# Moving the second pair of a batch ahead of the norm and fold of the batch before it, at two of three seams

## Chip, cores and metric

The kernel runs on one core of a Trainium2 chip. The metric is the device time in microseconds of one execution; lower is better. Before the change the median of three runs is 1578.78 us (1577.32 to 1579.91).

## What is computed

Three stages, one after the other, all in float32: attention with a top-32 mask in each row, a block that adds the real part of a 2-D Fourier transform and then an MLP behind a layer norm, and a second MLP behind a layer norm with a gain.

```python
batch, n_heads, seq, head_dim = 4, 8, 576, 64          # attention
scores = scale * np.matmul(q, k.transpose(0, 1, 3, 2))
kth = np.partition(scores, -32, axis=-1)[..., -32:-31]
scores = np.where(scores >= kth, scores, -1e9)
attn = np.exp(scores - max); attn = attn / (sum + 1e-9); x = attn @ v    # to (4, 576, 512)

X = np.fft.fft(np.fft.fft(x, axis=1), axis=2)          # first block
u = x + np.real(X)
x = u + np.maximum(norm(u) @ w_ch1, 0) @ w_ch2         # 512 -> 2048 -> 512

x = x + np.maximum((norm(x) * g) @ w_ch1, 0) @ w_ch2   # second block
```

## The kernel before, in words

The program is written out by hand, one instruction list for each engine, with semaphores between them; each engine works through its own list in the order of the code. So a list is also a queue, and the order of the code around a seam is what the change touches.

**Attention tiles.** A batch has 36 attention tiles (`NT`) of 128 rows by 576 keys, taken as 18 pairs. For one pair, VectorE's `pair` (L812) finds the 32 largest of each row in four rounds of `max` (L823) and `match_replace` (L835), writes the negated maximum after the first `max` (L830, `nmx`), and at the end multiplies the exponentials by the mask (L842). ScalarE copies scores out of PSUM into the four-deep ring `sc` (`scores_out`, L656), computes the exponentials into `ex` (`exps`, L662, which waits for `nmx`), copies the transposed probabilities `pT` (`probs_out`, L669), and brings a tile pair's output home as `xT` (L682) and `xr` (L691). TensorE transposes the masked probabilities (`probs_T`, L447), makes the scores of four tiles further on (`scores`, L427), multiplies by the values (`values`, L469) and transposes back (`values_back`, L477, into `XB`). One such round of TensorE and ScalarE is a `slot`.

**Two batches at once.** `body(ba, bm)` has the attention of batch `ba` and the first MLP block of batch `bm = ba - 1`. It is called as `body(0, None)`, `body(1, 0)`, `body(2, 1)`, `body(3, 2)`, `body(None, 3)`. In slots 4 to 35 TensorE does one of the 32 MLP units of batch `bm` (L495 into `Hp`, L510 into `Ac`) beside each attention tile. The place where one body ends and the next begins is a seam; "first seam" is that between `body(0, None)` and `body(1, 0)`, "fourth seam" that before `body(None, 3)`.

**The work of a seam.** When the last tile of a batch is home in `xr`, VectorE's `norm_fold` (L846: L850 to L871) divides by the row sums and folds the batch into even and odd parts for the transform. It first waits for the last `xr` copy. `resid` (L915) adds the second half of the MLP output in `Ac` to `u`; it waits (`s_m2`) for all MLP units of the batch before. TensorE does slots 0 and 1 of the new batch, then `dft_tokens` (L523, L530; it waits for fold and residual), called the token transform below, slots 2 and 3, then `dft_width` (L543, L547), called the width transform. ScalarE copies the token transform into `aT` (L699) between slots 1 and 2. VectorE's `combine` (L874, first instruction L886) waits for the first columns of the width transform; behind it come the layer norm and TensorE's transposes (L556), and only then the fourth pair and the first MLP unit.

VectorE's list at the end of one body and the head of the next is, before the change:

```python
                if ba is not None and ba + 1 < B:
                    pair(ba + 1, 0)
                if ba is not None:
                    norm_fold(ba)
                if bm is not None:
                    dve.wait_ge(s_m2, NU * (bm + 1))
                    resid(group_chunks(1), ...)
                # next body
                    pair(ba, 1)
                    pair(ba, 2)
                # combine(bm, 0) ...
```

ScalarE's list in slots 0 and 1 leaves the exponentials of the second pair out of slot 0 and does them behind slot 1, whose last copy (`x_back`, L691) waits for the norm.

Of the kernel before, what the change touches and what calls it, by code (L numbers as in the profile page):

```python
# [5 lines left out]
B, H, S, D = 4, 8, 576, 64  # L6
# [8 lines left out]
NT = NHP * TPP  # L15
# [22 lines left out]
def width(c):  # L38

    return P if c < CF else TAIL  # L40
# [47 lines left out]
def build(nc, q, k, v, g2, w_raw, seq_t, wid_t, alt_t, w_split, x1, out):  # L88
# [4 lines left out]
    with ctx:  # L93
# [130 lines left out]
        def cols(c):  # L224

            return slice(c * P, c * P + width(c))
# [419 lines left out]
        def _(act):  # L646
# [11 lines left out]
            def exps(b, i):  # L658
                act.wait_ge(s_negmax, NT // 2 * b + i // 2 + 1)
                if b > 0 or i >= RING:  # L660
                    act.wait_ge(s_pT_ps, NT * b + i + 1 - RING)
                nc.scalar.activation(ex[:, i % RING, 0:S], sc[:, i % RING, :], ACT.Exp, bias=nmx[:, i % RING:i % RING + 1],  # L662
                                     scale=1.0 / np.sqrt(D)).then_inc(s_exp, 1)
# [76 lines left out]
            def slot(ba, bm, i):  # L740
                if ba is not None:
                    probs_out(ba, i)
                    if NT * ba + i + RING < NT * B:
                        scores_out(*divmod(NT * ba + i + RING, NT))
                n = NU * bm + i - LEAD if bm is not None and i >= LEAD else None
                if ba is not None and i % 2 == 0 and NT * ba + i + 2 < NT * B and not (bm is not None and i == 0):
                    exps(*divmod(NT * ba + i + 2, NT))
                    exps(*divmod(NT * ba + i + 3, NT))
                if n is not None:
                    gc = gcols((i - LEAD) // KF)  # L750
                    relu_out(gc.stop - gc.start, n)
                if ba is not None:
                    x_out(ba, i)
                if bm is None and i < KF:
                    weights_high(i)
                if n is not None:
                    if n >= UP:
                        w2_high(n)
                        w1_high(n + 2)
                    if ba is None and i - LEAD >= KF:  # L760
                        un_group(0, (i - LEAD) % KF)
                if ba is not None:
                    x_back(ba, i)

            def body(ba, bm):
                if bm is None:
                    for i in range(RING):
                        scores_out(ba, i)
                    exps(ba, 0)
                    exps(ba, 1)  # L770
                elif ba is None:
                    w1_high(UP)
                    w1_high(UP + 1)
                if ba is not None:
                    slot(ba, bm, 0)
                    slot(ba, bm, 1)
                if bm is not None:
                    if ba is not None:
                        exps(ba, 2)
                        exps(ba, 3)  # L780
                    for m in range(4):
                        aT_out(bm, m)
                if ba is not None:
                    slot(ba, bm, 2)
                    slot(ba, bm, 3)
                if bm is not None:
                    for c in range(C):

                        un_out(uh[:, :, cols(c)], C * bm + c, width(c), (s_h_ps, NU * bm) if c == 0 else None)
                for i in range(LEAD, NT):  # L790
                    slot(ba, bm, i)
# [19 lines left out]
        def _(dve):  # L811
            def pair(b, n):  # L812

                tiles = (2 * n, 2 * n + 1)
                t0, k0 = 4 * NT * b + 8 * n, 3 * NT * b + 6 * n
                for r in range(ROUNDS):
                    for a, i in enumerate(tiles):
                        if r == 0:
                            dve.wait_ge(s_sc_sb, NT * b + (i + 1 if tile_of(i)[1] == CF else tiles[1] + 1))
                        else:  # L820
                            dve.wait_ge(s_struck, k0 + 2 * (r - 1) + a + 1)
                        src = sc[:, i % RING, :] if r == 0 else wk[:, a, :]
                        nc.vector.max(top[:, i % RING, r, :], src).then_inc(s_top, 1)  # L823
                    if r + 1 == ROUNDS:
                        break
                    if r == 0:

                        lo = tiles[0] % RING
                        dve.wait_ge(s_top, t0 + 2)
                        nc.vector.tensor_scalar(nmx[:, lo:lo + 2], top[:, lo:lo + 2, 0, 0], -1.0 / np.sqrt(D), None,  # L830
                                                ALU.mult).then_inc(s_negmax, 1)
                    for a, i in enumerate(tiles):
                        dve.wait_ge(s_top, t0 + 2 * r + a + 1)
                        src = sc[:, i % RING, :] if r == 0 else wk[:, a, :]
                        nc.vector.match_replace(out=wk[:, a, :], in_to_replace=top[:, i % RING, r, :], in_values=src,  # L835
                                                imm_value=STRUCK).then_inc(s_struck, 1)
                for a, i in enumerate(tiles):
                    dve.wait_ge(s_exp, NT * b + i + 1)
                    dve.wait_ge(s_top, t0 + 2 * (ROUNDS - 1) + a + 1)
                    hp, c, head = tile_of(i)  # L840
                    total = None if c == CF else dsum[:, b % 2, c, 2 * hp + head:2 * hp + head + 1]
                    nc.vector.scalar_tensor_tensor(out=ex[:, i % RING, 0:S], in0=sc[:, i % RING, :],  # L842
                                                   scalar=top[:, i % RING, ROUNDS - 1, 7:8], in1=ex[:, i % RING, 0:S],
                                                   op0=ALU.is_ge, op1=ALU.mult, accum_out=total).then_inc(s_masked, 1)
# [119 lines left out]
            def body(ba, bm):  # L964
                if bm is None:
                    pair(ba, 0)
                if ba is None:
                    split_w1_low(UP)
                    split_w1_low(UP + 1)
                if ba is not None:  # L970
                    pair(ba, 1)
                    pair(ba, 2)
                if bm is not None:
                    for j in range(J + 1):
                        if j < J:
                            combine(bm, j)
                            for c in range(2 * j, min(2 * j + 2, C)):
                                stats(u[0:width(c), c, :], c, C * bm + c, width(c))
                        if j >= 1:
                            for c in range(2 * j - 2, min(2 * j, C)):  # L980
                                if c >= 2:
                                    un_low(ul[:, :, cols(c - 2)], uh[:, :, cols(c - 2)], C * bm + c - 2, P)
                                normalise(u[0:width(c), c, :], c, C * bm + c, width(c), c % 2, s_un)
                    for c in range(CF - 1, C):
                        un_low(ul[:, :, cols(c)], uh[:, :, cols(c)], C * bm + c, width(c))
                if ba is None:
                    for j in range(NU):
                        if j == KF + 1:
                            dve.wait_ge(s_m2, NU * bm + KF)
                            resid(group_chunks(0), [width(c) for c in group_chunks(0)], u)  # L990
                        gc = gcols(j // KF)
                        unit(UP + j, gc.stop - gc.start)
                        if j >= KF:
                            next_group(0, j % KF)
                for n in range(3, NT // 2):
                    if ba is not None:
                        pair(ba, n)
                    if bm is not None and ba is not None and n == 11:
                        dve.wait_ge(s_m2, NU * bm + KF)
                        resid(group_chunks(0), [width(c) for c in group_chunks(0)], u)  # L1000
                if ba is not None and ba + 1 < B:
                    pair(ba + 1, 0)
                if ba is not None:
                    norm_fold(ba)
                if bm is not None:
                    dve.wait_ge(s_m2, NU * (bm + 1))
                    resid(group_chunks(1), [width(c) for c in group_chunks(1)], u)
# [61 lines left out]
```

## Time and profile before

| | |
|---|---|
| median of 3 runs | 1578.78 us |
| lowest, highest | 1577.32, 1579.91 us |
| the profiled execution, its own time | 1575.73 us |
| its span in the trace | 1573.9 us |
| TensorE busy | 1363.7 us, 87% |
| VectorE busy | 1224.3 us, 78% |
| ScalarE busy | 629.6 us, 40% |
| granted TensorE clock, mean | 0.916 of full speed |

The page gives the busy time of each engine, the chain of waits that ended last, and the costliest groups of instructions. The timeline gives one line for a run of like instructions: its start, its duration (both in us from the span's start), engine, line of the code, operation, and in brackets how long the engine was idle before it and which engine's instruction released it. A line's "start" is when it begins to run, so the time from one start to the next of different work on a busy engine is what the first work costs.

### The profile page before, as it was taken

The page shows a single profiled execution, that of the slowest core. Times are in us where ns is not written, and L with a number is a line of the kernel's source. Part 1 is how long each engine was busy: PE and PEld are TensorE (multiplying, and loading weights), DVE is VectorE, ACT ScalarE, POOL GpSimd, SP SyncE. Part 2 cuts the span into 40 slices and gives each one's busy share as a digit, 9 for nine tenths or more (in the row PEclk, how much of TensorE's full clock was granted, in tenths as well). Part 3 has the DMA queues.
Part 4 walks back from the last instruction along what each step waited for, and adds up shares of the span by engine and source line. Part 5 has one row for each costly group of instructions (what it writes and reads, how often), then busy time and mean ns, then how long its engine had stood idle before and what let it go on. Part 6 is the DMA issues. An engine that isn't in the chain of part 4 may idle for free.

```text
span 1573.9 us, 22191 instructions
## 1 busy us (share of the span) xinstructions
PE 1363.7 (87%) x7928; PEld 1073.0 (68%) x7928; DVE 1224.3 (78%) x2493; ACT 629.6 (40%) x1223; POOL 171.3 (11%) x233
## 2 busy tenths in 40 slices
PE   4665757898998799898799899599999999999997
PEld 2443433676775577676377677288898989898886
DVE  7999999999897999987999985554655546464543
ACT  3453432454453355344255444043433333343332
POOL 2340000111110111111111111100000000000000
PEclk9656769899999899999899999799999999999999
DMA  5672111265554066455045555054343443434331
GB/s 186 245 264 76 27 32 71 83 220 173 195 174 139 26 212 217 142 187 199 0 157 189 182 174 179 30 194 158 128 146 125 157 148 126 155 121 149 127 134 72
DMA packets 78302, 225.00 MB, mean 143 GB/s; under 512 B 25905, under 2 KB 25905, under 8 KB 76146
## 3 DMA queue, kind: packets, MB, share of 16 engines
q1 hardware_dynamic: 74786, 208.63, 39.3%
q0 software_dynamic: 3408, 14.95, 3.0%
q8 instruction: 65, 1.06, 0.3%
q14 instruction: 43, 0.35, 0.1%
HBM read 196.81 MB, written 26.21 MB: 142 GB/s over the span
## 4 chain that ended last, share of the span: by engine, by line
PE 53%; DVE 40%; issue 5%; ACT 1%; DMA 0%; DVEq 0%; POOL 0%; SPq 0%; ACTq 0%
PE Ac L510 24%; DVE top L823 15%; DVE wk L835 14%; PE Hp L495 13%; PE Sp L495 7%; DVE ex L842 3%; PE Tp L447 2%; PE Sp L427 2%; PE Tp L469 2%; PE Ac L523 1%; PE Tp L556 1%; DVE st L898 1%; DVE xn L855 1%; PE Tp L463 1%; DVE u L915 1%
## 5 line engine op out<-in xcount | busy, mean ns | idle before, releaser
L510 PE MATMUL Ac<-wr,hh 128*128 128x512 f32 x1216 | 387.2, 400 | 0.0
L823 DVE MAX8 top<-wk 128x8 f32<-128x576 f32 x432 | 304.8, 747 | 0.0
L495 PE MATMUL Hp<-uh,wr 128*128 128x256 f32 (+2 forms) x1280 | 294.4, 319 | 0.9 <-DVE ul L910 0.9
L510 PE MATMUL Ac<-wr,hl 128*128 128x512 f32 x608 | 250.0, 411 | 28.2 <-DVE u L915 16.9
L510 PEld LDWEIGHTS Ac<-wr,hh 128*128 128x128 f32 x1216 | 232.3, 191 | 45.8
L495 PEld LDWEIGHTS Hp<-uh,wr 128*128 128x128 f32 x1280 | 215.7, 191 | 43.8 <-issue 37.3
L835 DVE MATCH_REPLACE8 wk<-top,wk 128x576 f32<-128x576 f32 x288 | 211.7, 743 | 0.0
L447 PE MATMUL Tp<-ident,ex 128*128 128x128 f32 x720 | 132.4, 318 | 84.2 <-DVE ex L842 80.0
L495 PE MATMUL Hp<-ul,wr 128*128 128x256 f32 (+2 forms) x640 | 198.2, 310 | 0.0
L447 PEld LDWEIGHTS Tp<-ident,ex 128*128 128x128 f32 x720 | 98.3, 162 | 126.4 <-issue 83.9
L669 ACT ACTIVATE pT<-Tp 128x640 f32<-128x640 f32 x144 | 101.2, 703 | 195.8 <-PE Tp L447 195.7
L510 PEld LDWEIGHTS Ac<-wr,hl 128*128 128x128 f32 x608 | 115.6, 190 | 58.2 <-DVE u L915 17.9
L934 DVE SCALAR_TENSOR_TENSOR hl<-Hp,hh 128x384 fp32r<-128x384 f32 (+2 forms) x64 | 34.1, 533 | 148.1 <-ACT hh L716 148.1
L716 ACT ACTIVATE hh<-Hp 128x256 fp32r<-128x256 f32 (+2 forms) x160 | 69.0, 431 | 185.6 <-PE Hp L495 185.6
L338 POOL TENSOR_TENSOR hl<-hf,hh 128x256 fp32r<-128x256 f32 (+1 forms) x96 | 77.7, 810 | 514.0 <-ACT hh L716 514.0
L842 DVE SCALAR_TENSOR_TENSOR ex<-sc,top,ex 128x576 f32<-128x576 f32 x144 | 125.3, 907 | 0.0
L495 PE MATMUL Sp<-uh,wr 128*128 128x384 f32 (+2 forms) x512 | 125.2, 329 | 0.0
L823 DVE MAX8 top<-sc 128x8 f32<-128x576 f32 x144 | 102.2, 749 | 29.3 <-ACT sc L656 29.3
L427 PE MATMUL Sp<-kT,qT 64*128 64x288 f32 x512 | 116.4, 537 | 8.0 <-DMA kT<-in_k 4.4
L495 PEld LDWEIGHTS Hp<-ul,wr 128*128 128x128 f32 x640 | 122.5, 191 | 0.0
L662 ACT ACTIVATE ex<-sc,nmx 128x576 f32<-128x576 f32 x144 | 103.2, 767 | 16.1 <-DVE nmx L830 15.5
L835 DVE MATCH_REPLACE8 wk<-top,sc 128x576 f32<-128x576 f32 x144 | 105.8, 743 | 0.0
(112 smaller groups left out, 1683.0 us busy)
## 6 DMA issues: line engine op xcount, KB each, us to landing
wr<-w_split SPq DMA_DIRECT2D x192, 512.0 KB, 4.6
wf<-in_weights SPq DMA_DIRECT2D x80, 512.0 KB, 3.2
w_split<-wr SPq DMA_DIRECT2D x16, 1024.0 KB, 6.6
wk<-in_weights SPq DMA_DIRECT2D x32, 512.0 KB, 3.3
xr<-in_weights SPq DMA_DIRECT2D x32, 512.0 KB, 3.2
qT<-in_q SPq DMA_DIRECT2D x16, 288.0 KB, 5.3
kT<-in_k SPq DMA_DIRECT2D x16, 288.0 KB, 5.7
vn<-in_v SPq DMA_DIRECT2D x32, 128.0 KB, 5.3
```

Of the source, the lines that this page charges most:

```text
L338: pool.tensor_tensor(hl[:, n % 2, 0:w], hf[:, n % 2, 0:w], hh[:, n % 2, 0:w].bitcast(f32), ALU.subtract).then_inc(s_hl[0], 1)
L427: last = nc.tensor.matmul(Sp[:, h, 0:HALF], qT[hd, par, c * P:(c + 1) * P], kT[hd, par, n], start=True, stop=True)
L447: last = nc.tensor.transpose(Tp[:, c * P:(c + 1) * P], ex[:, i % RING, c * P:(c + 1) * P], ident[:, :])
L495: last = nc.tensor.matmul(hidden(n)[:, 0:tok.stop - tok.start], a[:, kd * P:(kd + 1) * P], x[:, kd, tok], start=(kd == 0 and j == 0), stop ...
L510: last = nc.tensor.matmul(Ac[:, j, :], a[:, n % 2, j * P:(j + 1) * P], w, start=(f == 0 and m == 0), stop=(f == KF - 1 and m == 2))
L662: nc.scalar.activation(ex[:, i % RING, 0:S], sc[:, i % RING, :], ACT.Exp, bias=nmx[:, i % RING:i % RING + 1], scale=1.0 / np.sqrt(D)).then ...
L669: nc.scalar.activation(pT[:, i % 2, :], Tp[:, 0:C * P], ACT.Copy).then_inc(s_pT_sb, 1)
L716: nc.scalar.activation(hh[:, n % 2, 0:w], hidden(n)[:, 0:w], ACT.Relu).then_inc(s_h_sb, 1)
L823: nc.vector.max(top[:, i % RING, r, :], src).then_inc(s_top, 1)
L835: nc.vector.match_replace(out=wk[:, a, :], in_to_replace=top[:, i % RING, r, :], in_values=src, imm_value=STRUCK).then_inc(s_struck, 1)
L842: nc.vector.scalar_tensor_tensor(out=ex[:, i % RING, 0:S], in0=sc[:, i % RING, :], scalar=top[:, i % RING, ROUNDS - 1, 7:8], in1=ex[:, i % ...
L934: nc.vector.scalar_tensor_tensor(out=hl[:, n % 2, 0:w], in0=hidden(n)[:, 0:w], scalar=0.0, in1=hh[:, n % 2, 0:w].bitcast(f32), op0=ALU.max ...
```

## The change

Two things are done. On VectorE, at the second and third seam, `norm_fold` is taken out of the end of a body and put behind the second pair of the next one; it stays where it was for batches 0 and 3, that is at the first and the fourth seam. On ScalarE, at the first three seams, the exponentials of the second pair are done in slot 0 and not behind slot 1.

```diff
@@ -743,7 +743,7 @@   (ScalarE, slot)
-                if ba is not None and i % 2 == 0 and NT * ba + i + 2 < NT * B and not (bm is not None and i == 0):
+                if ba is not None and i % 2 == 0 and NT * ba + i + 2 < NT * B:
                     exps(*divmod(NT * ba + i + 2, NT))
                     exps(*divmod(NT * ba + i + 3, NT))
@@ -775,9 +775,6 @@   (ScalarE, body)
                 if bm is not None:
-                    if ba is not None:
-                        exps(ba, 2)
-                        exps(ba, 3)
                     for m in range(4):
                         aT_out(bm, m)
@@ -969,6 +966,8 @@   (VectorE, body)
                 if ba is not None:
                     pair(ba, 1)
+                    if ba >= 2:
+                        norm_fold(ba - 1)
                     pair(ba, 2)
@@ -1000,7 +999,7 @@   (VectorE, body)
                 if ba is not None and ba + 1 < B:
                     pair(ba + 1, 0)
-                if ba is not None:
+                if ba in (0, B - 1):
                     norm_fold(ba)
                 if bm is not None:
                     dve.wait_ge(s_m2, NU * (bm + 1))
```

How VectorE's list stands at the second seam, before the change, from the last mask of the new batch's first pair on (`den` and `xn` open the norm, `xf` is the fold's last output, `u<-u,Ac` the residual, `nmx` the maximum of a pair):

```order
386 L842 SCALAR_TENSOR_TENSOR ex,dsum<-sc,top,ex 128x576 [waits s_top,s_exp] x2
387 L850 TENSOR_SCALAR den<-dsum 128x32 [waits s_masked,s_xtail,s_x_sb]
...
390 L855 TENSOR_TENSOR xn<-xr,den 128x2560 [waits s_den]
...
399 L871 TENSOR_TENSOR xf<-xs 128x2x255
400 L915 TENSOR_TENSOR u<-u,Ac 128x512 [waits s_m2]
...
402 L915 TENSOR_TENSOR u<-u,Ac 64x512
403 L823 MAX top<-sc 128x8 [waits s_sc_sb] x2
404 L830 TENSOR_SCALAR nmx<-top 128x2 [waits s_top]
```

And after it (lines of the changed file stand three lower):

```order
386 L839 SCALAR_TENSOR_TENSOR ex,dsum<-sc,top,ex 128x576 [waits s_top,s_exp] x2
387 L912 TENSOR_TENSOR u<-u,Ac 128x512 [waits s_m2]
...
389 L912 TENSOR_TENSOR u<-u,Ac 64x512
390 L820 MAX top<-sc 128x8 [waits s_sc_sb] x2
391 L827 TENSOR_SCALAR nmx<-top 128x2 [waits s_top]
...
398 L839 SCALAR_TENSOR_TENSOR ex,dsum<-sc,top,ex 128x576 [waits s_top,s_exp] x2
399 L847 TENSOR_SCALAR den<-dsum 128x32 [waits s_masked,s_xtail,s_x_sb]
...
402 L852 TENSOR_TENSOR xn<-xr,den 128x2560 [waits s_den]
```

The norm and fold have moved behind the second pair, and the residual, which stood behind them, is now the first instruction behind the first pair.

ScalarE's list at the first seam, slots 0 and 1 of batch 1 (`pT` is the copy of a tile's transposed probabilities, `ex` the exponentials of the second pair, `aT` the token transform). The same five rows move at the second and third seam:

```order
 L669 ACTIVATE pT<-Tp 128x640
 L656 ACTIVATE sc<-Sp 128x2x288
-L669 ACTIVATE pT<-Tp 128x640
-L656 ACTIVATE sc<-Sp 128x2x288
-L682 ACTIVATE xT<-Tp 128x128
-L691 ACTIVATE xr<-Tp 128x2x64
-L662 ACTIVATE ex<-sc,nmx 128x576 x2
+L662 ACTIVATE ex<-sc,nmx 128x576 x2
+L669 ACTIVATE pT<-Tp 128x640
+L656 ACTIVATE sc<-Sp 128x2x288
+L682 ACTIVATE xT<-Tp 128x128
+L691 ACTIVATE xr<-Tp 128x2x64
```

The exponentials now stand ahead of slot 1's four copies. TensorE's, the Pool queue's and SP's lists are unchanged.

## Rows read from the trace of the kernel before

**Rows 1.** The page: busy time and share of each engine, chain that ended last

```profile
PE 1363.7 (87%) x7928; PEld 1073.0 (68%) x7928; DVE 1224.3 (78%) x2493; ACT 629.6 (40%) x1223; POOL 171.3 (11%) x233
...
PE 53%; DVE 40%; issue 5%; ACT 1%; DMA 0%; DVEq 0%; POOL 0%; SPq 0%; ACTq 0%
```

**Rows 2.** Timeline of VectorE, second seam: start, duration, line, operation [idle before, releaser]

```profile
484.74 0.18 DVE L850 TENSOR_SCALAR den<-dsum 128x32 f32<-128x32 f32 x1 [8.31 <-ACT xr L691]
...
492.62 1.87 DVE L915 TENSOR_TENSOR u<-u,Ac 128x512 f32<-128x512 f32 x3
494.41 1.41 DVE L823 MAX8 top<-sc 128x8 f32<-128x576 f32 x2
...
505.73 1.42 DVE L823 MAX8 top<-sc 128x8 f32<-128x576 f32 x2
...
517.05 0.69 DVE L886 TENSOR_TENSOR u<-xn,Ac 128x514 f32<-128x514 f32 x1
```

**Rows 3.** Timeline of TensorE, second seam

```profile
483.59 0.63 PE L510 MATMUL Ac<-wr,hh 128*128 128x512 f32 x2
...
487.54 1.31 PE L469 MATMUL Tp<-pT,vn 128*64 128x128 f32 x20 [0.20 <-ACT pT L669]
...
494.63 6.49 PE L523 MATMUL Ac<-seq,xf 128*128 128x320 f32 x14 [5.09 <-DVE u L915]
...
512.89 0.70 PE L543 MATMUL Ac<-wid,aT 128*128 128x257 f32 x2 [0.43 <-ACT xr L691]
```

**Rows 4.** Timeline of VectorE, third seam

```profile
734.19 0.18 DVE L850 TENSOR_SCALAR den<-dsum 128x32 f32<-128x32 f32 x1 [8.31 <-ACT xr L691]
...
768.33 0.69 DVE L886 TENSOR_TENSOR u<-xn,Ac 128x514 f32<-128x514 f32 x1 [1.75 <-PE Ac L543]
```

**Rows 5.** Timeline of TensorE, third seam

```profile
733.04 0.63 PE L510 MATMUL Ac<-wr,hh 128*128 128x512 f32 x2
...
744.07 8.99 PE L523 MATMUL Ac<-seq,xf 128*128 128x320 f32 x14 [5.08 <-DVE u L915]
...
765.39 0.70 PE L543 MATMUL Ac<-wid,aT 128*128 128x257 f32 x2 [0.43 <-ACT xr L691]
```

**Rows 6.** Timeline of ScalarE, second seam

```profile
476.67 0.65 ACT L656 ACTIVATE sc<-Sp 128x576 f32<-128x576 f32 x1
...
508.37 1.43 ACT L662 ACTIVATE ex<-sc,nmx 128x576 f32<-128x576 f32 x2
```

**Rows 7.** Timeline of VectorE, first seam

```profile
236.07 0.17 DVE L850 TENSOR_SCALAR den<-dsum 128x32 f32<-128x32 f32 x1
...
243.93 1.42 DVE L823 MAX8 top<-sc 128x8 f32<-128x576 f32 x2
...
266.57 0.69 DVE L886 TENSOR_TENSOR u<-xn,Ac 128x514 f32<-128x514 f32 x1
```

**Rows 8.** Timeline of TensorE, first seam

```profile
240.02 1.31 PE L469 MATMUL Tp<-pT,vn 128*64 128x128 f32 x20 [0.20 <-ACT pT L669]
241.70 0.33 PE L477 MATMUL Tp<-ident,xT 128*128 128x128 f32 x1 [0.37 <-ACT xT L682]
244.07 6.42 PE L523 MATMUL Ac<-seq,xf 128*128 128x320 f32 x14 [2.05 <-DVE xf L871]
```

**Rows 9.** Timeline of ScalarE, first seam

```profile
239.17 0.70 ACT L669 ACTIVATE pT<-Tp 128x640 f32<-128x640 f32 x1 [0.36 <-PE Tp L447]
...
246.93 0.41 ACT L699 ACTIVATE aT<-Ac 128x320 f32<-128x320 f32 x1
```

**Rows 10.** Windows: engines' busy us, granted clock (0.87, 0.68), DMA; seams two, three

```profile
494.00:510.00 16.00, 14.59 (x48) 6.49 (x48) 15.93 (x35) 6.07 (x11) 1.15 (x2) 0.87 0.12 42
744.00:760.00 16.00, 15.93 (x39) 6.66 (x39) 15.93 (x36) 3.56 (x7) 1.15 (x2) 0.68 0.11 41
```

**Rows 11.** Timeline of TensorE and VectorE, fourth seam, which has no new batch

```profile
992.59 8.28 PE L523 MATMUL Ac<-seq,xf 128*128 128x320 f32 x14 [10.29 <-DVE u L915]
...
1009.60 0.69 DVE L886 TENSOR_TENSOR u<-xn,Ac 128x514 f32<-128x514 f32 x1 [15.96 <-PE Ac L543]
```

## The prediction

> **What bounds the kernel now.** I read the page first: of the span of 1573.9 us, VectorE is busy 78% and the chain of waits runs 53% through TensorE and 40% through VectorE [rows 1]. So neither engine alone sets the time, and a change at the seams must be judged at the seams. I then read the timeline of VectorE, ScalarE and TensorE around each of the four places where a batch is finished.
>
> At the second seam VectorE stands idle for 8.31 us before the first instruction of the norm, until 484.74, and the releaser is ScalarE's last `xr` copy [rows 2]. TensorE meanwhile is in full work: its last `Ac` matmuls of that batch (L510) start at 483.59 and last 0.63, so they end at 484.22 [rows 3]. The seam then goes: norm and fold, the residual (L915), the second pair of the new batch, its third pair, the first `combine` (L886) at 517.05 [rows 2]. TensorE starts the token transform (L523) at 494.63, right behind the residual. Then come slots 2 and 3 of the new batch and the width transform (L543) at 512.89 [rows 3]. From the start of a width transform to the `combine` that waits for its first columns it takes 768.33 - 765.39 = 2.94 us, read at the third seam, where VectorE did wait for it [rows 4, 5]. At the second seam the columns were ready at 512.89 + 2.94 = 515.83, before VectorE came at 517.05. The way from token transform to `combine` is therefore 515.83 - 494.63 = **21.20 us**, and it lies hidden behind two pairs on VectorE, with only 1.22 us to spare. The change takes one of those two pairs away from this place. That is the whole argument.
>
> **Part 1: VectorE's order at seams two and three.** Nothing is added or removed. Durations, from start to start [rows 2]: norm and fold 492.62 - 484.74 = 7.88; residual 494.41 - 492.62 = 1.79; a pair 505.73 - 494.41 = 11.32; together 20.99. The thing to see is what stands at the head after the first pair: no longer the norm, but the residual, since it closes the old body and the second pair opens the next one. It waits for all `Ac` matmuls of the batch, done at 484.22. The norm waited until 484.74. So the idle stretch is not filled: it shrinks by 0.52 us. The second pair's scores were copied from 476.67 to 477.32 [rows 6] and the pair could run, but it is queued behind the residual.
>
> From 484.22 VectorE does residual, pair, norm and fold: 484.22 + 20.99 = 505.21. Fold to token transform takes 244.07 - 243.93 = 0.14 us at the first seam [rows 7, 8]. So the token transform starts at 505.35 instead of 494.63, 10.7 us later. The third pair (11.32) is the only cover left for the 21.20: `combine` starts at 505.35 + 21.20 = 526.55 instead of 517.05, **+9.50 us**. Third seam, the same way: last `Ac` matmul over at 733.04 + 0.63 = 733.67 [rows 5], token transform at 733.67 + 20.99 + 0.14 = 754.80, `combine` at 776.00 against 768.33 [rows 4], **+7.67**. It is less because VectorE had already waited there.
>
> What else is moved with it: the third pair's two masks need ScalarE's exponentials, which stand behind the four `aT` copies. They started at 508.37, that is 13.74 us after the token transform [rows 6, 3], so now at about 519. The pair's last instructions, the masks, would end at 505.21 + 11.32 = 516.53; they will wait some 5 us for the exponentials, but are over by about 521 to 525, before the columns come; this wait lies inside the other. The stores of the old batch on the Pool queue are released by the residual, which now ends about 8 us sooner: worth nothing, their next reader is `combine`. SP's loads wait for matmuls that keep their order.
>
> **Part 2: ScalarE's order at seams one, two and three.** The exponentials of the second pair move ahead of the second `pT` copy (tile 1). At seams two and three the pair runs before the norm, so they can start at about 487.7, and the `pT` copy behind them is some 3 us late, long before the fold is done: no cost. At the first seam, though, VectorE still does norm and fold first. There ScalarE sits on the exponentials, and the `pT` copy that was done at 239.17 starts only behind them, where today the first `aT` copy starts: 246.93 [rows 9]. From that copy to the end of the `XB` transpose it took 241.70 + 0.33 - 239.17 = 2.86 us [rows 8], and TensorE does this ahead of the token transform. So that starts at 246.93 + 2.86 = 249.79, not 244.07. With 21.20 behind it, `combine` starts at 270.99, against 266.57 [rows 7]: **+4.42 us**, after 1.4 us of slack are eaten.
>
> After `combine` both engines wait for one another up to the third pair's end, so a late `combine` shifts VectorE and TensorE alike. I cost the rest of a batch at nothing either way. The fourth seam keeps its order.
>
> **Part 3: TensorE's clock.** The 14 matmuls of the token transform took 6.49 us after 5.09 idle at the second seam, and 8.99 after 5.08 idle at the third [rows 3, 5]; granted clock 0.87 against 0.68 over 16 us [rows 10], a mix of the two levels, 2.4 and 1.2 GHz. At the fourth, after 10.29 idle, they took 8.28 [rows 11]. So a start at the lower level costs 8.28 - 6.42 = 1.86 us, with 6.42 the first seam's [rows 8]. At the third the whole way to `combine` was 768.33 - 744.07 = 24.26 instead of 21.20 us, a price of 3.06. After the change TensorE has only the 1.31 us of `values` (L469) and a transpose of 0.33 between about 487.5, where `values` starts today [rows 3], and 505.35; at the first seam it idles from 240.02 [rows 8] to 246.93 + 0.85 = 247.78, when it has the late `pT` (0.85 as from 239.17 to 240.02). Both are nearer to the fourth seam's row than to the second's, so I take a low start at all three, at the middle of the two prices, 2.46. The Trainium skill, "TensorE: Matmul & The Clock Gate", section "What's actually happening", states "the default state is throttled, and activity releases the throttle": by that all three seams start low, and the sum lies at 27 to 31; by the second seam's row alone it would be 21.6. The third and fourth seams' rows agree with the page, the second's does not.
>
> **Sum.** At the higher clock: 4.42 + 9.50 + 7.67 = 21.6 us. With a low start at 1.86 each: 27.2; at 3.06 each: 30.8; at 2.46: **29.0 us** slower. The profiled execution took 1575.73 us (beside its span of 1573.9), which gives 1604.7; it is 3.05 below the median of the runs, 1578.78, on which the forecast stands: **1607.8 us**. About 0.2%, 3 us, is what a measurement of this kernel tells from no change.
>
> **Rivals.**
> *A: the pair does fill the idle stretch* (chance 0.04). If the residual did not hold the queue, the pair would run from 477.32 to 488.64, norm and fold to 496.52, residual to 498.31, token transform at 498.45, `combine` at 519.65: +2.60. At the third seam, 249.45 us later (734.19 - 484.74) [rows 4, 2], 769.10 against 768.33: +0.77. With the first seam's 4.42 that is +7.8, 1586.6 us. For it: the scores are there at 477.32. Against: the residual is written ahead of the pair and waits for matmuls that end at 484.22. The Trainium skill, same page, section "Architectural detail: the array is 16× 32×32, not 1× 128×128", calls VectorE's queue a strict FIFO; by that rule the pair can't pass the waiting residual. The trace agrees as far as it goes: VectorE did nothing for 8.31 us, most of it beside ready scores.
> *B: faster* (0.02). Should the idle stretch be filled and the way from token transform to `combine` be no longer than the one pair left, VectorE's own work decides: `combine` at 498.31 + 11.32 = 509.63 instead of 517.05, 7.4 gained, and 759.08 instead of 768.33 at the third seam, 9.3 gained; with the first seam back in its slack that is 16.7 us, 1562.1. The turning point is a way of 11.3 us in place of 21.2. Even at the fourth seam, where slots 2 and 3 don't exist, it takes 1009.60 - 992.59 = 17.01 [rows 11].
> *C: the delay is absorbed before the next seam* (0.03), 1578.8. For it: VectorE has 8.31 us to spare at each end of a batch. Against: it spends them waiting for TensorE, which starts its MLP units only behind the seam and would be just as late.
> *D: my mechanism, clock high throughout* (within the forecast's 0.91, at its lower end): +21.6, 1600.4.
>
> **How the numbers follow.** The forecast and D together hold 0.91. Their own span is 21.6 to 30.8 us above 1578.8, so 1600 to 1610; the lower end goes down by 2 for the scatter and for handoffs taken slightly too long, the upper up by 4, since a low clock that lasts longer than in any row here would add 1 to 2 us at each seam. So 1598 to 1614; A, B and C stay outside, 0.09. Slower: 0.91 + 0.04 = 0.95. Same: 0.03. Faster: 0.02.
>
> **What would show it.** In the profile after: VectorE idle about 7.8 us (8.31 - 0.52) before the residual, released by TensorE's `Ac`, at seams two and three. No wait for `xr` before their norm. Two new waits on VectorE: some 5 us before the third pair's masks, for ScalarE's `ex`, and some 5 before the first `combine`, for TensorE's L543. TensorE idle 13 us before the token transform, which starts near 505 + the first seam's delay. At the first seam, token transform near 250. The prediction is wrong if `combine` follows the third pair without idling, or if the spacing of the first two norms (248.67 today, 484.74 against 236.07 [rows 2, 7]) does not grow by 4 to 8 us.

## The result, and the profile after

The changed kernel takes 1608.97 us (median of 4 runs, 1607.87 to 1609.76) against 1578.67 us before: 30.3 us slower, ratio 1.0192, 95% interval 1.0174 to 1.0209. (Ratios and their intervals are estimates from the executions of both kernels, and a ratio need not be the quotient of the two medians.) The profiled execution took 1609.76 us; its span is 34.0 us longer than the span before (1607.9 against 1573.9).

The page of the changed kernel, the lines that answer to [rows 1]:

```profile
span 1607.9 us, 22191 instructions
...
PE 1372.4 (85%) x7928; PEld 1075.9 (67%) x7928; DVE 1224.4 (76%) x2493; ACT 628.9 (39%) x1223; POOL 172.3 (11%) x233
...
PE 55%; DVE 38%; issue 5%; ACT 1%; DMA 0%; DVEq 0%; POOL 0%; SPq 0%; ACTq 0%
```

VectorE's work is the same to 0.1 us and the instruction counts are equal, so on VectorE the whole 34 us are waiting. TensorE is busy 8.7 us longer with the same number of matmuls.

The second seam on VectorE after the change (compare [rows 2]; lines stand three lower):

```profile
487.70 1.88 DVE L912 TENSOR_TENSOR u<-u,Ac 128x512 f32<-128x512 f32 x3 [7.83 <-PE Ac L510]
489.50 1.41 DVE L820 MAX8 top<-sc 128x8 f32<-128x576 f32 x2
...
500.81 0.18 DVE L847 TENSOR_SCALAR den<-dsum 128x32 f32<-128x32 f32 x1
...
508.68 1.41 DVE L820 MAX8 top<-sc 128x8 f32<-128x576 f32 x2
...
531.64 0.82 DVE L839 SCALAR_TENSOR_TENSOR ex<-sc,top,ex 128x576 f32<-128x576 f32 x1 [13.03 <-ACT ex L662]
...
538.30 0.69 DVE L883 TENSOR_TENSOR u<-xn,Ac 128x514 f32<-128x514 f32 x1 [5.09 <-PE Ac L543]
```

The residual stands at the head of the queue and the idle stretch before it is still 7.83 us. The second pair begins behind it at 489.50, the norm at 500.81, the third pair at 508.68, and `combine` comes after two new waits. TensorE at the same seam (compare [rows 3]):

```profile
487.04 0.62 PE L510 MATMUL Ac<-wr,hh 128*128 128x512 f32 x2
...
493.32 1.44 PE L469 MATMUL Tp<-pT,vn 128*64 128x128 f32 x20 [2.55 <-ACT pT L669]
495.13 0.48 PE L477 MATMUL Tp<-ident,xT 128*128 128x128 f32 x1 [0.37 <-ACT xT L682]
508.82 9.02 PE L523 MATMUL Ac<-seq,xf 128*128 128x320 f32 x14 [13.21 <-DVE xf L868]
517.77 2.29 PE L530 MATMUL Ac<-seq,xs 128*1 128x320 f32 x4
...
530.18 1.33 PE L447 MATMUL Tp<-ident,ex 128*128 128x128 f32 x5
531.44 0.96 PE L427 MATMUL Sp<-kT,qT 64*128 64x288 f32 x4
...
535.37 0.70 PE L543 MATMUL Ac<-wid,aT 128*128 128x257 f32 x2 [0.43 <-ACT xr L691]
```

It idles 13.21 us, then runs at the lower clock level into slot 3. The five transposes of slot 3 take 1.33 us; before the change they took 0.77:

```profile
507.88 0.77 PE L447 MATMUL Tp<-ident,ex 128*128 128x128 f32 x5
```

At the third seam the first row of the token transform is this one:

```profile
776.65 9.02 PE L523 MATMUL Ac<-seq,xf 128*128 128x320 f32 x14 [12.25 <-DVE xf L868]
```

The way from token transform to `combine` is 538.30 - 508.82 = 29.48 us at the second seam and 801.46 - 776.65 = 24.81 us at the third. The granted clock by window, whose columns are the window, then busy us of TensorE, its weight loads, VectorE, ScalarE and Pool, then granted clock, DMA share and GB/s (second seam, third seam, the idle stretch, the work before it):

```profile
508.00:538.00 30.00, 27.87 (x79) 12.85 (x80) 12.15 (x27) 6.12 (x12) 0.00 (x0) 0.60 0.00 1
776.00:801.00 25.00, 22.33 (x79) 10.38 (x80) 11.98 (x26) 6.11 (x12) 0.00 (x0) 0.76 0.00 1
...
496.00:508.00 12.00, 0.00 (x0) 0.00 (x0) 11.90 (x23) 0.28 (x1) 0.00 (x0) 0.50 0.16 63
470.00:487.00 17.00, 17.00 (x115) 13.57 (x112) 9.87 (x23) 6.85 (x15) 2.62 (x3) 1.00 0.44 151
```

VectorE at the first, third and fourth seam (compare [rows 7], [rows 4] and, for `combine`, [rows 11]; the norm of the fourth seam stood at 982.70 before):

```profile
235.80 0.18 DVE L847 TENSOR_SCALAR den<-dsum 128x32 f32<-128x32 f32 x1
...
270.62 0.69 DVE L883 TENSOR_TENSOR u<-xn,Ac 128x514 f32<-128x514 f32 x1 [4.22 <-PE Ac L543]
...
755.53 1.88 DVE L912 TENSOR_TENSOR u<-u,Ac 128x512 f32<-128x512 f32 x3 [7.83 <-PE Ac L510]
...
801.46 0.69 DVE L883 TENSOR_TENSOR u<-xn,Ac 128x514 f32<-128x514 f32 x1 [5.09 <-PE Ac L543]
...
1016.12 0.18 DVE L847 TENSOR_SCALAR den<-dsum 128x32 f32<-128x32 f32 x1 [17.13 <-ACT xr L691]
...
1044.78 0.69 DVE L883 TENSOR_TENSOR u<-xn,Ac 128x514 f32<-128x514 f32 x1 [17.71 <-PE Ac L543]
```

From these rows the 34.0 us can be laid out, seam by seam, as the time to the first `combine`. At the first seam from the norm: 270.62 - 235.80 = 34.82 against 30.50, +4.3. At the second from the last `Ac` matmul: 538.30 - 487.66 = 50.64 against 32.83, +17.8. At the third: 801.46 - 755.49 (0.04 before the residual, as at the second) = 45.97 against 34.66, +11.3. At the fourth, whose order is untouched, from the norm: 28.66 against 26.90, +1.8. All other stretches together are 1.2 us shorter. Such differences occur by themselves: the first norm starts anywhere from 232.36 to 236.07 in the twelve profiled executions of this document, though all the programs are the same up to there.

### The profile page after: what moved, and what is told of

Read it like the earlier page. It is cut to its first block, busy times and chain, and to the rows that moved or that the text cites. A ratio compares the mean times of both kernels' runs of the same rounds, so it can differ in the third digit from the quotient of the medians.

```text
span 1607.9 us, 22191 instructions
## 1 busy us (share of the span) xinstructions
PE 1372.4 (85%) x7928; PEld 1075.9 (67%) x7928; DVE 1224.4 (76%) x2493; ACT 628.9 (39%) x1223; POOL 172.3 (11%) x233
## 4 chain that ended last, share of the span: by engine, by line
PE 55%; DVE 38%; issue 5%; ACT 1%; DMA 0%; DVEq 0%; POOL 0%; SPq 0%; ACTq 0%
PE Ac L510 23%; DVE top L820 14%; DVE wk L832 13%; PE Hp L495 13%; PE Sp L495 7%; DVE ex L839 3%; PE Ac L523 2%; PE Tp L447 2%; PE Tp L469 2%; PE Sp L427 2%; PE Tp L556 1%; DVE st L895 1%; DVE xn L852 1%; PE Ac L530 1%; DVE u L912 1%
## 5 line engine op out<-in xcount | busy, mean ns | idle before, releaser
L469 PE MATMUL Tp<-pT,vn 128*64 128x128 f32 x1280 | 91.9, 294 | 26.7 <-ACT pT L669 26.3
L469 PEld LDWEIGHTS Tp<-pT,vn 128*64 128x64 f32 x1280 | 75.5, 147 | 47.9 <-ACT pT L669 24.2
```

Source lines behind the costliest of these rows:

```text
L469: last = nc.tensor.matmul(OT[h * D:(h + 1) * D, :], vn[:, par, c, h, 0:D], pT[:, h, c * P:(c + 1) * P], start=(c == 0), stop=(c == C - 1))
```

## The experiments

Theory 1 is that of the prediction: the loss is the way from token transform to `combine`, of which one pair covers only 11.3 us, and the rest is the clock. Theory 2: the loss is the idle stretch that stays unfilled because the residual stands before the pair, and with it filled the kernel would be faster than before. All times are medians; the kernel before measured 1578.1 to 1578.7 beside them.

### ScalarE's part of the change alone (e1_scalar_half)

```diff
 (kernel before)
-                if ... and not (bm is not None and i == 0):
+                if ...:
...
-                    if ba is not None:
-                        exps(ba, 2)
-                        exps(ba, 3)
```

> The kernel before with the ScalarE part of the change alone: the exponentials of the second pair stand in slot 0 at seams one to three, VectorE's list is untouched. Theory 1 (what costs is the way from token transform to combine, once it is no longer covered): ScalarE is held until the second pair's maximum at every seam, the late pT copy puts the token transform off by 5.7 us, 1.2 to 1.4 of it slack: +4.4 at the first, +4.4 at the second, +2.6 at the third seam at the higher clock, 11 us in all, and 2 to 3 more for each seam that starts at the lower clock: 1590 to 1599 us. Rival (the ScalarE part is harmless, the loss is VectorE's alone): 1578.7.

Measured 1587.28 us, ratio 1.0063 (1.0048 to 1.0078): 9 us slower than before. The rival falls, and theory 1's range of 1590 to 1599 was missed by 2.7 us: it was too dear. The three seams, profiled, against [rows 7], [rows 2] and [rows 4]:

```profile
268.35 0.69 DVE L883 TENSOR_TENSOR u<-xn,Ac 128x514 f32<-128x514 f32 x1 [4.04 <-PE Ac L543]
...
523.31 0.69 DVE L883 TENSOR_TENSOR u<-xn,Ac 128x514 f32<-128x514 f32 x1 [5.09 <-PE Ac L543]
...
777.27 0.69 DVE L883 TENSOR_TENSOR u<-xn,Ac 128x514 f32<-128x514 f32 x1 [3.85 <-PE Ac L543]
```

With norms at 233.71, 485.82 and 741.04, norm to `combine` grew by 4.1, 5.2 and 2.1 us, near the 4.4, 4.4 and 2.6 at the higher clock. The 2 to 3 us more per seam for the clock did not come. The first 14 matmuls of the token transform took 5.27, 6.27 and 5.01 us, against 8.99 for a set wholly at the lower level. The late `values` and transpose stand directly ahead of them here and took part of the low stretch (at the second seam 2.40 us for 1.31).

### The first seam put back (e2_first_seam_back)

```diff
 (changed kernel, ScalarE)
-                if ... NT * ba + i + 2 < NT * B:
+                if ... NT * ba + i + 2 < NT * B and not (ba == 1 and i == 0):
...
+                    if ba == 1:
+                        exps(ba, 2)
+                        exps(ba, 3)
```

> The change without its ScalarE part at the first seam. Theory 1: the first seam's combine is back behind the third pair, 4.3 us sooner than in the changed kernel, seams two and three unchanged: 1604.7 us, 1.0165 of before. Rival (the first seam has no part in it): 1609.

Measured 1604.62 us (1599.95 to 1608.43), ratio 1.0168 (1.0140 to 1.0196): the difference of the medians is 4.3 us, as theory 1 has it, though the runs scatter over 8.5 us, so that this run alone proves little. The trace shows it: the first `combine` is again right behind the third pair, 30.5 us after the norm (265.26 - 234.74) as before the change.

### The idle stretch filled (e3_idle_filled)

```diff
 (e2, VectorE)
                         norm_fold(ba - 1)
+                        dve.wait_ge(s_m2, NU * (ba - 1))
+                        resid(group_chunks(1), ...)
...
-                if bm is not None:
+                if bm is not None and ba not in (1, 2):
```

> As the run before this, and the residual is put behind norm and fold at seams two and three, so that VectorE can start the second pair in its idle stretch. Theory 1: the pair runs from 477.3, the token transform starts at 498.45 instead of 505.35 (times of the kernel before), but its way of 21.2 us is still longer than the one pair behind it: +2.6 and +0.8 at the higher clock, 2 to 4 more per seam at the lower, 1582 to 1590 us. Theory 2 (the loss is the unfilled idle stretch, the residual at the queue's head is its cause): with it filled the kernel is faster than before by up to 7.4 and 9.3 us, 1562 to 1570.

Measured 1595.0 us (1588.47 to 1596.57), ratio 1.0112 (1.0095 to 1.0129). The idle stretch before the pair is gone and the kernel is still 16.7 us slower than before, where theory 2 had 1562 to 1570. So theory 2 falls as it was put. Filling the stretch brought back 9.6 us (1604.6 to 1595.0); theory 2 needed 35 or more. The median missed theory 1's range of 1582 to 1590 by 5 us. The profile suggests the reason:

```profile
497.85 7.73 PE L523 MATMUL Ac<-seq,xf 128*128 128x320 f32 x14 [8.02 <-DVE u L915]
...
752.11 8.99 PE L523 MATMUL Ac<-seq,xf 128*128 128x320 f32 x14 [8.03 <-DVE u L915]
```

`combine` came at 520.28 and 779.36: ways of 22.4 and 27.3 us in the same program with the same order. What differs is how long the lower clock lasted: the mean granted clock was 0.85 from 497 to 521 and 0.68 from 752 to 780. The four executions agree with it: the one of 1588.47 us had a mean granted clock of 0.916, the three of 1594.89 to 1596.57 had 0.899 to 0.901.

### TensorE kept at work before the token transform (e4_warm_filler)

```diff
 (changed kernel, TensorE, ahead of dft_tokens)
+                    if bm >= 1 and ba is not None:
+                        pe.wait_ge(s_h_sb, NU * bm)
+                        for _ in range(20):
+                            nc.tensor.matmul(Hp[:, 0:SO], ident[:, :], seq[:, 0, 0, :], start=True, stop=True)
```

> The changed kernel, and TensorE does 20 further matmuls of 128x320 into Hp, whose result nobody reads, ahead of the token transform at seams two and three, where it otherwise idles 12 to 13 us. Theory 1 with the clock as its last part: the token transform starts at the same time at the higher clock, and the way to combine goes from 29.5 and 24.8 us back to 21.2: up to 12 us sooner than the changed kernel, 1597 to 1603 us; the 21.6 us of the sum at the higher clock stay. Rival (the slow matmuls at the seams are not what separates 21.6 from 30): 1609.

Measured 1596.32 us, ratio 1.0127 (1.0102 to 1.0152): 12.7 us sooner than the changed kernel, with 40 matmuls more, and 0.7 below the expected range. Second and third seam:

```profile
508.80 4.82 PE L523 MATMUL Ac<-seq,xf 128*128 128x320 f32 x14 [1.31 <-DVE xf L872]
...
530.74 0.69 DVE L887 TENSOR_TENSOR u<-xn,Ac 128x514 f32<-128x514 f32 x1 [7.51 <-PE Ac L543]
...
769.60 4.79 PE L523 MATMUL Ac<-seq,xf 128*128 128x320 f32 x14
...
789.09 0.69 DVE L887 TENSOR_TENSOR u<-xn,Ac 128x514 f32<-128x514 f32 x1 [5.09 <-PE Ac L543]
```

The 14 matmuls take 4.8 us, and the ways are 21.9 and 19.5 us instead of 29.5 and 24.8. So the clock has its share, and a way wholly at the higher level (third seam) is 19.5 us, not the 21.2 that I had taken for it. Not all of the 12.7 us is the filler's work: the fourth seam, which has no filler here, was 3.5 us shorter too in this execution (its way 15.31 us against 18.77).

### The way shortened (e5_short_way), and a step of it alone (e6_early_exp)

```diff
 (e3; e6 has the ScalarE part, e5 both)
 (ScalarE, ahead of the aT copies; left out of slot 2)
+                    elif ba is not None:
+                        exps(ba, 4)
+                        exps(ba, 5)
 (TensorE, at seams two and three; tile_T is probs_T and scores of a slot)
-                    slot(ba, bm, 2)
-                    slot(ba, bm, 3)
...
+                    dft_width(bm, 0)
+                    tile_T(ba, 2)
+                    dft_width(bm, 1)
+                    tile_T(ba, 3)
+                    dft_width(bm, 2)
+                    values(ba, 3)
+                    values_back(ba, 3)
...
```

> The run with the filled idle stretch, and ScalarE does the third pair's exponentials ahead of the aT copies at seams two and three; TensorE's list as before. Theory 1: VectorE's wait of 6 to 13 us before the third pair's masks goes, but its whole time turns up in the wait for the width transform, since the columns come last: 1595 us as without it, within 2. Rival (the masks' wait for the exponentials is what delays combine): 6 us or more sooner per seam, 1583 or less.

> The run with the filled idle stretch (third one), and the way from token transform to combine is shortened at seams two and three: TensorE does the width transform's first part ahead of slots 2 and 3 and its other parts between their pieces, and ScalarE does the third pair's exponentials ahead of the aT copies. Theory 1 (the loss is the way that one pair does not cover): about 6 us of slots leave the way, 22.4 and 27.3 become some 16 and 21, combine 12 us sooner over the two seams; the third part of the width transform may give 1 or 2 us of each back. 1580 to 1586 us against 1595; near the kernel before, or faster. Rival (the way is not what counts, only VectorE's order): 1595 as that run.

With the early exponentials alone: 1592.13 us (1583.76 to 1594.28), 2.9 less than e3, within the runs' scatter. VectorE's wait for `ex` is gone and turns up in the next one:

```profile
508.68 0.81 DVE L845 SCALAR_TENSOR_TENSOR ex<-sc,top,ex 128x576 f32<-128x576 f32 x1
...
527.41 0.69 DVE L889 TENSOR_TENSOR u<-xn,Ac 128x514 f32<-128x514 f32 x1 [17.91 <-PE Ac L543]
```

So the new, long wait of 13.03 us before the masks in the changed kernel costs nothing that these runs can tell: it lies inside the wait for the columns. With the way shortened as well: 1579.63 us, ratio 1.0005 (0.9974 to 1.0037). That is 15.4 us less than e3 and 12.5 less than e6, from which it differs in TensorE's list alone. It is the strongest evidence that the way counts. The way was shortened only with the stretch filled; a short way with the residual still at the head of the queue was not run. The runs scatter from 1570 to 1589 us. In the profiled one, TensorE's first rows at the second and third seam are

```profile
496.31 8.99 PE L523 MATMUL Ac<-seq,xf 128*128 128x320 f32 x14 [8.03 <-DVE u L933]
...
752.33 7.76 PE L523 MATMUL Ac<-seq,xf 128*128 128x320 f32 x14 [8.02 <-DVE u L933]
```

with `combine` at 521.08 and 768.82: ways of 24.8 us, low up to slot 2, and of 16.5, low only at its start.

### The clock taken out of the comparison (e7_before_filler, e9_filled_warm, e10_change_warm)

```diff
 (kernel before: a, b = 12, 24;  e3: 16, 24;  e2: 20, 24)
+                    spare = 0 if bm == 0 else a if ba is not None else b
+                    if spare:
+                        pe.wait_ge(s_h_sb, NU * bm)
+                        for _ in range(spare): (the same matmul into Hp)
```

> The kernel before, and TensorE does 12 further matmuls of 128x320 into Hp, whose result nobody reads, ahead of the token transform at seams two and three, and 24 at the fourth. Theory 1: the low clock is paid for in the kernel before too, where the way is not covered: 1.8 us at the third seam and 2 to 3.5 at the fourth, 1572 to 1576 us. Rival (the cover hides the clock's share in the kernel before): 1578.

> The run with the filled idle stretch (first seam and way as before), with 16 further matmuls ahead of the token transform at seams two and three and 24 at the fourth, to be compared with the kernel before with its filler (1571.65). Theory 1: with the clock taken out, the way is 19.6 us against one pair of 11.3, the fold is 3.7 us later than in the kernel before: combine 1 to 2 us later at each seam, 1574 to 1577 us, still no gain from a filled idle stretch. Rival (the filled idle stretch is worth its 8 us per seam once the clock is high): 1556 to 1560.

> The change without its ScalarE part at the first seam, with 20 further matmuls ahead of the token transform at seams two and three and 24 at the fourth, against the kernel before with its filler (1571.65). Theory 1: the order alone costs 505.35 + 19.6 = 524.95 against about 517 at either seam, 8 us each: 1586 to 1590 us, and the rest of the 26 us by which this order is slower without the filler (1604.6 against 1578.7) is the clock. Rival (the order costs all of it, the clock is the same for both): 1597.

The kernel before with it: 1571.65 us, ratio 0.9942 (0.9924 to 0.9961), 7 us faster by the medians. So the low clock was being paid for before the change too. The two profiled executions show only part of the 7 us at the seams: from the last `Ac` matmul to `combine` the third is 1.8 us shorter and the fourth 1.1, the second 0.5 longer (the filler puts its token transform off by 1.2 us, and the clock falls in the middle of its way: eight matmuls of L543 take 3.80 us instead of 2.00). Of the rest, 3.7 of the 5.4 us between their spans lie ahead of the first norm, where the programs are the same.

The filled stretch with it: 1574.77 (ratio to before 0.9984, 0.9963 to 1.0005), that is 3.1 us above e7, as theory 1 has it; the two seams of the profiled executions account for 0.9 and 1.4 of it. TensorE's rows at the two seams, and `combine` at the second:

```profile
495.57 4.71 PE L523 MATMUL Ac<-seq,xf 128*128 128x320 f32 x14
...
746.21 4.72 PE L523 MATMUL Ac<-seq,xf 128*128 128x320 f32 x14
...
514.98 0.69 DVE L891 TENSOR_TENSOR u<-xn,Ac 128x514 f32<-128x514 f32 x1 [5.09 <-PE Ac L543]
```

At the third it stands at 765.62: a way of 19.4 us at both. The change (first seam as before) with it: 1592.53 (ratio 1.0083, 1.0052 to 1.0114), 20.9 us above e7 and 2.5 above my range. From the end of the last `Ac` matmul (481.65 and 742.83; in e7 480.56 and 730.74) `combine` comes after

```profile
524.75 0.69 DVE L891 TENSOR_TENSOR u<-xn,Ac 128x514 f32<-128x514 f32 x1 [7.51 <-PE Ac L543]
...
783.51 0.69 DVE L891 TENSOR_TENSOR u<-xn,Ac 128x514 f32<-128x514 f32 x1 [5.09 <-PE Ac L543]
```

43.1 and 40.7 us, in e7 after

```profile
513.89 0.69 DVE L891 TENSOR_TENSOR u<-xn,Ac 128x514 f32<-128x514 f32 x1 [0.42 <-PE Ac L543]
...
763.56 0.69 DVE L891 TENSOR_TENSOR u<-xn,Ac 128x514 f32<-128x514 f32 x1
```

33.3 and 32.8 us: +9.8 and +7.9. The second seam of e10 still holds some 2.4 us of low clock (a way of 21.94 us against 19.51 at its third). The clock fell again in the middle of the way (windows of e10 before and behind that point, then TensorE's rows there; the first row of L543 took 0.70 us at the higher level):

```profile
489.00:519.00 30.00, 27.18 (x110) 15.52 (x110) 25.04 (x51) 6.11 (x12) 0.00 (x0) 0.95 0.10 39
519.00:530.00 11.00, 10.60 (x22) 6.14 (x22) 4.78 (x11) 0.28 (x1) 1.22 (x4) 0.53 0.00 0
```

```profile
512.83 0.77 PE L447 MATMUL Tp<-ident,ex 128*128 128x128 f32 x5
...
519.40 1.22 PE L543 MATMUL Ac<-wid,aT 128*128 128x257 f32 x2 [0.43 <-ACT xr L696]
```

So the order of VectorE's part costs some 15 us at the two seams (7.4 and 7.9). Without the filler the same two orders differ by 26 us; the rest is the clock, to the 3 us by which these executions differ outside the seams.

These runs also say how much of the order's cost hangs on the stretch. With it filled, the time from the last `Ac` matmul to `combine` is 34.19 us at both seams, against 43.10 and 40.68 in e10 and 33.33 and 32.82 in e7. So filling brings back nearly all of it: 17.8 of the 20.9 us by the medians.

### The short way at the higher clock (e8_short_filler)

The edit is e5 with 16 and 24 of the same matmuls.

> The run with the short way, with 16 of the same further matmuls ahead of the token transform at seams two and three, 24 at the fourth. Theory 1: at the higher clock the way is some 13.5 us, little more than the pair beside it, so that combine starts about 5 us sooner than in the kernel before at the second and 7 at the third seam, and the fourth gains 2 to 3.5: 1564 to 1569 us, faster than both kernels. Rival (the residue is elsewhere): no faster than the kernel before with the same filler.

Measured 1565.91 us (1563.06 to 1566.77), ratio 0.9904 (0.9869 to 0.9939): 13 us faster than the kernel before, 43 faster than the changed one, 5.7 faster than e7. `combine` waits 2.70 us where it waited 5 to 18 (second seam; the third is the same):

```profile
512.18 0.69 DVE L909 TENSOR_TENSOR u<-xn,Ac 128x514 f32<-128x514 f32 x1 [2.70 <-PE Ac L543]
```

The moved pair is a gain after all, once the way behind the token transform has become nearly as short as the one pair beside it: 13.5 us. The kernel before with a short way was not run. In e7 `combine` waited 0.42 us at the second seam and not at all at the third, so a shorter way could hardly have brought it forward there. From the last `Ac` matmul to `combine` e8 takes 28.2 us at both seams, 5.1 and 4.6 less than e7; the medians differ by only 5.7 of these 9.7 us, and where the rest goes is not shown.

The eight kernels side by side, medians in us:

| | without filler | with filler (12, 20, 16, 16 at seams two and three) |
|---|---|---|
| kernel before | 1578.3 to 1578.7 | 1571.65 |
| change, first seam put back | 1604.62 | 1592.53 |
| and the stretch filled | 1595.0 | 1574.77 |
| and the way shortened | 1579.63 | 1565.91 |

The two theories are thus not alternatives. The pair that stands ahead of the norm puts the token transform off by as much of it as runs behind the last `Ac` matmul, and takes its own 11.3 us of cover from the way. Filling the stretch lowers the first cost (17.8 us with the filler, 9.6 without), shortening the way lowers the second (8.9 and 15.4). Theory 2 was wrong in this, that the first alone would make the kernel faster.

## Why the prediction was right

The forecast was 1607.8 us (29.0 slower) and the result 1608.97 (30.3 slower), inside the range. By its steps:

- **The residual holds the queue, the idle stretch stays.** Predicted 7.8 us, measured 7.83, released by `Ac`. The token transform started 508.82 - 487.66 = 21.16 us after the last `Ac` matmul; predicted 20.99 + 0.14 = 21.13.
- **The uncovered way.** Shown by e5 against e6: a shorter way brings back 12.5 us with VectorE's order left as it was. But the uncovered way is not "the whole argument", as the prediction has it: by the prediction's own sum, 6.9 us of the loss at each seam (505.35 against rival A's 498.45) hang on the residual's place and only 2.6 and 0.8 on the way alone. e9 and e10 bear that division out.
- **First seam, +4.42 and 2.46 for the clock.** Measured +4.32 in all. That the sum without the clock fits is in part luck. The late `values` ran low (2.40 us for 1.31), so the token transform came 14.73 us behind the norm and not 13.72; but the way behind it was 20.09 us and not 21.20, since the token transform was low only at its start, 5.46 us for 14 matmuls. The slack there was 1.3 us, not 1.4.
- **The clock at seams two and three, 2.46 each: mis-sized.** This is the term that failed, in two ways. The 21.20 us that I called the way at the higher clock came from a seam with a granted clock of 0.87 and had some of the low level in it; e9 gives 19.4. The second seam of before was no start at the higher level either: its 14 matmuls took 6.49 us where e9's take 4.71 and a set wholly at the lower level 8.99. So 8.28 - 6.42 = 1.86 was not the price of a low start; over these 14 alone it is up to 4.3 us. And a low start lasted longer than in any row of before: the ways were 29.5 and 24.8 us in the profiled execution, where I had 23.7 for each.
- **The sum.** Between the two profiled executions: second seam 5.8 us above its terms, third 1.2, fourth 1.8, first 2.6 below, all else 1.2 below; 29.0 becomes 34.0. The medians differ by 30.3, since the profiled execution of before was 3 us below its median and that of the changed kernel 0.8 above. Part of the closeness of forecast and result is luck: errors of opposite sign, and a profiled second seam 5.8 us off its terms.
- **The fourth seam, costed at nothing,** was 1.8 us longer at an unchanged order. Its 14 matmuls took 8.99 us against 8.28, and the four behind them 2.28 against 1.24: this was the clock.
- **The masks' wait.** Predicted some 5 us and without effect; it was 13.0 and 8.4 us, and without effect that the runs can tell (e6).
- **Rival A, the filled stretch,** was put at +7.8 us with the first seam's 4.4, hence +3.4 without. At the higher clock that is what e9 shows against e7 (3.1). Without the filler e3 is 16.7 us slower than before; the ways of 22.4 and 27.3 us show the clock in it.
- **A test that I had put wrongly.** The spacing of the first two norms grew by 16 us, not by 4 to 8: the norm now stands behind residual and pair as well, 13.1 us. From the first norm to the second seam's last `Ac` matmul it grew by 251.86 - 248.15 = 3.7 us, which is the first seam's share.

Not settled: why one seam's low clock ends after some 11 us of work and another's after 22, in the same program. The runs only show that it does. Whether this also makes the executions of one kernel scatter is open. e5 scatters over 19 us, but its executions of 1570.17 and 1589.01 us had nearly the same mean granted clock, 0.913 and 0.912; and the kernel before, over 3.7 us in the seven runs beside e1 to e4, scatters over 11.4 in the 24 beside e5 to e8.

## What to carry to other kernels

Before moving work into an idle stretch, ask what that work was covering where it stood: here two pairs covered a way of 19 to 21 us, the move left one pair of 11.3 over it, and 8 to 10 us were bare, for a stretch of 8. Then look at what stands at the head of the queue in front of the moved work, since an older wait there keeps the stretch unfilled: at the higher clock that alone was 17.8 of the 20.9 us lost. And when a change leaves TensorE idle longer ahead of a chain of small matmuls, price the whole chain at the lower clock as the upper bound, not only its first few matmuls.

## What the runs showed of the hardware

- TensorE stayed at the lower level for 22 us of nearly unbroken work, from 508.82 to about 531 (five transposes still take 1.33 us at 530.18), after 13.21 us of idling; the granted clock of that window is 0.60 with TensorE busy 27.87 of 30 us. At the third seam it rose after some 11 us, from 776.65 to about 788 (9.02 us for the first 14 matmuls).
- In e10 it fell to the lower level at about 519, after 30 us in which TensorE was busy for 27.18 and was granted a mean clock of 0.95; the longest idle gap in these 30 us was 1.20.
- Matmuls without a use, 12 to 24 ahead of a chain that others wait for, made an otherwise unchanged program 7 us faster by the medians (e7, ratio 0.9942). Its two profiled executions place 2.4 us of this at the seams.
